# Set attention and two dense layers on one core: x loaded once and transposed, h folded into its transpose, stage-2 scores turned in 32x32 squares and stacked by DMA

## The diff under test

x now arrives only in its transposed layout (128 rows, runs of 480 tokens), and TensorE makes the token rows that stage 1 needs; w_out1 is loaded between two groups of x. The weighted partial sums of h are added on VectorE, and three matmuls with a scaled fold matrix give h already transposed. The first chunk of stage 2 has a short path of its own; the other scores are turned by VectorE in 32x32 squares, normalised in seven groups spread over the iterations, turned again, and copied into the stack by 16 DMAs per chunk. From the 22nd tile on, VectorE and no longer ScalarE writes the rounded copy of the first activation. The scores of stage 2 get a PSUM bank of their own, and the output of the second layer now has one bank where it had two; its copy at step 7 stands behind that step's gelu subtraction in VectorE's order.

```diff
-        H1_BANK, H2_BANK, Y_BANK, OUT_BANK = (0, 1), (2, 3), (4, 7), (5, 6)
+        S2_BANK, H2_BANK, Y_BANK, OUT_BANK = 6, (2, 3), (4, 7), 5
...
+            load_x(3)
             sp.dma_start(w_out1_sb[:, :], w_out1).then_inc(w_out1_loaded, 16)
+            load_x(4)
...
+                if exists(c):
+                    g = c // 4
+                    first = c * BLOCK - GROUPS2[g][0]
+                    sp.wait_ge(stack_turned, 2 * (g + 1))
+                    if c >= 2:
+                        sp.wait_ge(h1_ready, (c - 1) * TILES)
+                    for s in range(4):
+                        for q in range(QUARTERS):
+                            source = (hi_t, lo_t)[s // 2]
+                            sp.dma_start(a_stack[s * M:(s + 1) * M, c % 2, q * BLOCK:(q + 1) * BLOCK].bitcast(fp32),
+                                         source[q * M:(q + 1) * M, first:first + BLOCK]).then_inc(stack_loaded[c % 2], 16)
...
+            for k in range(2):
+                nc.tensor.matmul(ps[:, HT_BANK, 0:128], h_part[:, k, :], fold_r[:, :], start=(k == 0), stop=False)
+            pe.wait_ge(h_added, GROUPS - 2)
+            nc.tensor.matmul(ps[:, HT_BANK, 0:128], h_part[:, 2, :], fold_r[:, :], start=False, stop=True).then_inc(ht_folded, 1)
...
-                        out = ps[:, OUT_BANK[out_half], 0:TOK]
-                        if at(t, 0) and f % 4 == 0:
-                            pe.wait_ge(w2_ready, PIECES + f // 4 + 1)
-                        if f == 0 and (not isinstance(t, int) or t >= 2):
-                            pe.wait_ge(out_copied, t - 1)
+                        out = ps[:, OUT_BANK, 0:TOK]
+                        if t == 0 and f % 4 == 0:
+                            pe.wait_ge(w2_ready, PIECES + f // 4 + 1)
+                        if t >= 1 and f == 0:
+                            pe.wait_ge(out_copied, t)
...
-                    if p == STEP_STACK and exists(i + 1):
-                        turn_pack(i + 1, 1 - half)
...
+                        if n < HI_BY_ACT:
+                            nc.scalar.activation(leaky[:, p % DEPTH, :], h1, ACT.Prelu, alpha=SLOPE)
+                            nc.scalar.activation(relu_hi[:, p % DEPTH, :], h1, ACT.Prelu, alpha=SLOPE).then_inc(relu_ready, 1)
+                        else:
+                            nc.scalar.activation(leaky[:, p % DEPTH, :], h1, ACT.Prelu, alpha=SLOPE).then_inc(relu_ready, 1)
...
+                        if n >= HI_BY_ACT:
+                            nc.vector.tensor_copy(relu_hi[:, p % DEPTH, :], leaky[:, p % DEPTH, :]).then_inc(relu_hi_ready, 1)
+                            dve.wait_ge(relu_hi_ready, n - HI_BY_ACT + 1)
                         nc.vector.tensor_tensor(relu_lo[:, p % DEPTH, :], leaky[:, p % DEPTH, :],
                                                 relu_hi[:, p % DEPTH, :].bitcast(fp32), ALU.subtract).then_inc(relu_split, 1)
...
+                    t, f = behind(i - 1, p, LAG_IN2)
+                    if exists(t):
+                        dve.wait_ge(gelu_ready, t * TILES + f + 1)
+                        nc.vector.tensor_tensor(gelu_lo[:, f % DEPTH, :], gelu[:, f % DEPTH, :],
+                                                gelu_hi[:, f % DEPTH, :].bitcast(fp32), ALU.subtract).then_inc(gelu_split, 1)
                     if p == STEP_OUT and exists(i - 2):
-                        dve.wait_ge(out_ready, i - 1)
...
+                        nc.vector.tensor_copy(out_sb[:, t % 2, :], ps[:, OUT_BANK, 0:TOK]).then_inc(out_copied, 1)
+                    for g in range(GROUPS):
+                        prepare_scores(g, since(SCORES_AT[g], i, p))
+                        normalise(g, since(NORM_AT[g], i, p))
...
-                    if p == step_prepare(i) and exists(i + 1):
-                        prepare(i + 1)
```

More of the change, by code:

```diff
@@ L218, in exists, with since, stacks_before, h1_bank @@
         def exists(chunk):
[L219 to L257, removed]
+            return 0 <= chunk < CHUNKS
+        def since(begin, i, p):
+            return (i - begin[0]) * TILES + p - begin[1]
+        def stacks_before(c):
+            return (c + 1) // 2
+        def h1_bank(n):
+            return n % 4 if n < TILES + 4 else n % 2
+        def h1_before(n):
+            return max((k for k in range(max(0, n - 8), n) if h1_bank(k) == h1_bank(n)), default=None)
         block = ctx.enter_context(nc.Block())
@@ L262, in _, with load_x @@
         def _(sp):
+            def load_x(g):
+                sp.dma_start(x_t_q[:, :, tokens(g)], x_t_dram[:, :, tokens(g)]).then_inc(x_loaded[g], 16)
             sp.dma_start(inducing_sb[:, :], inducing_transposed).then_inc(ind_loaded, 16)
[L264 to L274, removed]
+            for q in range(QUARTERS):
+                sp.dma_start(x_t_q[:, q, tokens(0)], x_t_dram[:, q, tokens(0)]).then_inc(x_quarter_loaded[q], 16)
@@ L330, in _ @@
         def _(pe):
-            def turn_x(g):
-                first, end = GROUPS1[g]
-                if g in X_T_LOADED:
-                    return
-                if g not in BY_QUARTERS:
-                    pe.wait_ge(x_blk_loaded[g], 16)
-                n = turned_before(g)
-                for q in range(QUARTERS):
-                    if g in BY_QUARTERS:
-                        pe.wait_ge(x_quarter_loaded[g][q], 16)
-                    if n >= 1:
-                        pe.wait_ge((x_t_even, x_t_odd)[q % 2], 2 * (n - 1) + q // 2 + 1)
-                    for b in range(first, end):
-                        col = (b * QUARTERS + q) * C
-                        last = nc.tensor.transpose(ps[:, q, (b - first) * BLOCK:(b - first + 1) * BLOCK],
-                                                   x_blk[:, col:col + C], ident[0:BLOCK, 0:BLOCK])
-                    last.then_inc(x_turned, 1)
@@ L351, in s1, with turn_x @@
-            def s1(g):
-                if g in X_T_LOADED:
-                    pe.wait_ge(x_t_loaded[g], 16)
-                if g >= 1:
-                    pe.wait_ge(exp1_ready, g)
-                for q in range(QUARTERS):
-                    if g not in X_T_LOADED:
-                        pe.wait_ge((x_t_even, x_t_odd)[q % 2], 2 * turned_before(g) + q // 2 + 1)
-                    last = nc.tensor.matmul(ps[q * M:(q + 1) * M, S1_BANK, 0:n_tokens(GROUPS1[g])], inducing_sb[:, :],
-                                            x_t_q[:, q, tokens(GROUPS1[g])], start=True, stop=True)
+            def turn_x(g, q):
+                if g == 0:
+                    pe.wait_ge(x_quarter_loaded[q], 16)
+                elif q == 0:
+                    pe.wait_ge(x_loaded[g], 16)
+                k = g * QUARTERS + q
+                if k >= len(X_BANK):
+                    before = k - len(X_BANK)
+                    pe.wait_ge((x_even_copied, x_odd_copied)[before % 2], before // 2 + 1)
+                for j in range(n_blocks(g)):
+                    t = (GROUPS1[g][0] + j) * BLOCK
+                    last = nc.tensor.transpose(ps[0:BLOCK, X_BANK[k % len(X_BANK)], j * C:(j + 1) * C],
+                                               x_t_q[:, q, t:t + BLOCK], ident[:, :])
+                last.then_inc(x_turned, 1)
@@ L361, in s1 @@
+            def s1(g):
+                if g >= 1:
+                    pe.wait_ge(x_loaded[g], 16)
+                if g >= 2:
+                    pe.wait_ge(exp1_ready, g - 1)
+                for q in range(QUARTERS):
+                    last = nc.tensor.matmul(ps[q * M:(q + 1) * M, S1_BANK[g % 2], 0:n_tokens(g)], inducing_sb[:, :],
+                                            x_t_q[:, q, tokens(g)], start=True, stop=True)
                 last.then_inc(s1_ready, 1)
             def turn_p1(g):
-                first, end = GROUPS1[g]
@@ L365, in turn_p1 @@
                 pe.wait_ge(exp1_ready, g + 1)
-                for b in range(first, end):
-                    last = nc.tensor.transpose(ps[0:BLOCK, P1_BANK, (b - first) * 128:(b - first + 1) * 128],
-                                               scores_t[:, b * BLOCK:(b + 1) * BLOCK], ident[:, :])
+                if g >= 1:
+                    pe.wait_ge(p1_copied, g)
+                for j in range(n_blocks(g)):
+                    last = nc.tensor.transpose(ps[0:BLOCK, P1_BANK, j * 128:(j + 1) * 128],
+                                               scores_t[:, g % 2, j * BLOCK:(j + 1) * BLOCK], ident[:, :])
@@ L369, in turn_p1 @@
                 last.then_inc(p1_turned, 1)
             def partial_h(g):
-                first, end = GROUPS1[g]
-                if g not in BY_QUARTERS:
-                    pe.wait_ge(x_blk_loaded[g], 16)
                 pe.wait_ge(p1_copied, g + 1)
-                for b in range(first, end):
+                pe.wait_ge(x_even_copied, 2 * (g + 1))
+                pe.wait_ge(x_odd_copied, 2 * (g + 1))
+                if g == LAST - 1:
+                    pe.wait_ge(x_odd_copied, 2 * LAST + 1)
@@ L377, in partial_h @@
+                for j in range(n_blocks(g)):
```

(207 more changed lines are left out.)

542 lines of the change are left out of this document (243 added, 299 removed).

## What the kernel has to compute

```python
def mab(q, kv):                       # C = 128, scale = 1/sqrt(C)
    s = scale * (q @ kv.transpose(0, 2, 1))
    s = s - s.max(-1, keepdims=True)
    a = np.exp(s)
    a /= a.sum(-1, keepdims=True) + 1e-09
    return a @ kv
h = mab(I, x)                         # stage 1: I 32x128, x 12480x128, float32
x = mab(x, h)                         # stage 2: 32 scores for each token
h1 = x @ w_in1;  x = np.maximum(0.01 * h1, h1) @ w_out1            # 128 -> 2048 -> 128
h2 = x @ w_in2;  out = (h2 / (1 + np.exp(-1.702 * h2))) @ w_out2   # 128 -> 2048 -> 128
```

## Baseline

| | before |
|---|---|
| median of 3 runs | 1000.3 us (999.17 to 1000.55) |
| the profiled execution's own time / its span | 998.19 us / 996.4 us |
| PE busy, 4757 matmuls | 973.0 us (98% of the span) |
| ACT busy / DVE busy / POOL busy | 865.2 / 652.1 / 25.6 us |
| chain that ended last | PE 93%, DMA 3%, ACT 2%, DVE 1% |
| last piece of x_blk in the chain lands | 35.52 us |
| h_t copied (end of stage 1) | 53.43 us |
| first leaky activation of the dense part starts | 64.67 us |
| mean granted TensorE clock | 0.991 |

### Profiler output for the unedited kernel

How to read it: one execution, slowest core, us unless ns; L and a number is a source line. 1 busy time by engine, 2 the same in 40 slices (tenths; PEclk the granted TensorE clock), 3 DMA queues, 4 the chain that set the end, 5 groups by cost and what they waited for, 6 DMA issues and landing times.

```text
span 996.4 us, 12799 instructions
## 1 busy us (share of the span) xinstructions
PE 973.0 (98%) x4757; PEld 819.2 (82%) x4757; DVE 652.1 (65%) x1177; ACT 865.2 (87%) x1778; POOL 25.6 (3%) x38
## 2 busy tenths in 40 slices
PE   7689999999999999999999999999999999999998
PEld 4446888888888888888888888888888888888887
DVE  3277766667667666766766676676666667667654
ACT  3359999989999999999999999999999999999986
POOL 0080000000000000000000000000000000000000
PEclk9889999999999999999999999999999999999999
DMA  9700000000000000000000000000000000000000
GB/s 208 260 1 1 1 11 11 0 11 11 1 11 11 11 1 11 11 1 11 10 2 9 11 11 1 11 11 1 11 11 10 1 10 11 1 11 11 9 3 21
DMA packets 9689, 18.80 MB, mean 19 GB/s; under 512 B 835, under 2 KB 8515, under 8 KB 8635
## 3 DMA queue, kind: packets, MB, share of 16 engines
q1 hardware_dynamic: 9627, 17.98, 6.1%
HBM read 11.58 MB, written 6.39 MB: 18 GB/s over the span
## 4 chain that ended last, share of the span: by engine, by line
PE 93%; DMA 3%; ACT 2%; DVE 1%; SPq 1%; issue 0%; DVEq 0%
PE ps L539 9%; PE ps L519 9%; PE ps L518 9%; PE ps L541 9%; PE ps L517 9%; PE ps L540 9%; PE ps L474 9%; PE ps L476 9%; PE ps L475 9%; PE ps L490 9%; DMA x_blk<-x_blocks 3%; PE ps L452 1%; ACT leaky L611 1%; ACT relu_hi L612 1%; SPq L268 0%; PE ps L347 0%
## 5 line engine op out<-in xcount | busy, mean ns | idle before, releaser
L761 DVE TENSOR_TENSOR gelu_lo<-gelu,gelu_hi 128x480 fp32r<-128x480 f32 x416 | 273.7, 658 | 190.9 <-ACT gelu_hi L630 190.2
L740 DVE TENSOR_TENSOR relu_lo<-leaky,relu_hi 128x480 fp32r<-128x480 f32 x416 | 275.7, 663 | 104.6 <-ACT relu_hi L612 102.6
L629 ACT ACTIVATE gelu<-ps 128x480 f32<-128x480 f32 x416 | 240.0, 577 | 81.6 <-PE ps L541 80.1
L612 ACT ACTIVATE relu_hi<-ps 128x480 fp32r<-128x480 f32 x416 | 248.2, 597 | 0.0
L611 ACT ACTIVATE leaky<-ps 128x480 f32<-128x480 f32 x416 | 243.7, 586 | 1.3 <-PE ps L490 1.3
L630 ACT ACTIVATE gelu_hi<-ps 128x480 fp32r<-128x480 f32 x416 | 237.5, 571 | 0.0
L474 PE MATMUL ps<-relu_lo,w_out_hi 128*128 128x480 f32 x416 | 161.9, 389 | 0.5 <-DVE relu_lo L740 0.5
L539 PE MATMUL ps<-y_lo,w_in_hi 128*128 128x480 f32 x416 | 158.4, 381 | 0.4 <-ACT gelu_hi L630 0.4
L476 PE MATMUL ps<-relu_hi,w_out_hi 128*128 128x480 f32 x416 | 158.4, 381 | 0.0
L490 PE MATMUL ps<-a_stack,g_stack 128*128 128x480 f32 x416 | 158.0, 380 | 0.0
L475 PE MATMUL ps<-relu_hi,w_out_lo 128*128 128x480 f32 x416 | 158.0, 380 | 0.0
(11 more groups left out here) (85 smaller groups left out, 636.6 us busy)
## 6 DMA issues: line engine op xcount, KB each, us to landing
out_chunks<-out_sb SPq DMA_DIRECT2D x26, 240.0 KB, 2.0
x_blk<-x_blocks SPq DMA_DIRECT2D x4, 960.0 KB, 15.9
w_out_sb<-w_out SPq DMA_DIRECT2D x2, 1024.0 KB, 28.1
w_in_sb<-w_in SPq DMA_DIRECT2D x2, 1024.0 KB, 32.5
x_blk<-x_blocks SPq DMA_DIRECT2D x8, 240.0 KB, 5.4
x_t<-x_transposed SPq DMA_DIRECT2D x1, 960.0 KB, 22.4
x_blk<-x_blocks SPq DMA_DIRECT2D x1, 480.0 KB, 27.5
inducing_sb<-inducing_transposed SPq DMA_DIRECT2D x1, 16.0 KB, 1.8
```

Source lines behind the costliest of these rows:

```text
L612: nc.scalar.activation(relu_hi[:, p % DEPTH, :], h1, ACT.Prelu, alpha=SLOPE).then_inc(relu_ready, 1)
L740: nc.vector.tensor_tensor(relu_lo[:, p % DEPTH, :], leaky[:, p % DEPTH, :], relu_hi[:, p % DEPTH, :].bitcast(fp32), ALU.subtract).then_inc ...
L761: nc.vector.tensor_tensor(gelu_lo[:, f % DEPTH, :], gelu[:, f % DEPTH, :], gelu_hi[:, f % DEPTH, :].bitcast(fp32), ALU.subtract).then_inc( ...
```

## Expected

TensorE was taken as the bound from about 100 us to the end. From 1000.3 us, gains of 20, output stops of 41 and late copies of 2 gave 1023 us, range 1005 to 1036.

## Measured

Slower: a run takes 4.0% more time than it did.

The changed kernel took 1039.34 us (median of 4 runs, 1038.21 to 1039.68), beside 999.73 us for the kernel before (median of 4 runs): 1.0396 times as long, 95% interval 1.0378 to 1.0414. The direction was forecast, the size was not: +39.6 us instead of +23, outside the range of 1005 to 1036.

What follows compares the result with a forecast made beforehand.

Steps and rivals of the forecast that it cites:

- this chain: Output matmul waits for the copy behind the gelu subtraction (1.49, 0.57, 0.65): TensorE stops 1.65 us, 25 chunks, 41 us.
- The rival case: Copy finishes before TensorE reaches the new chunk; only gains remain, about 980 us; chance of faster by over 0.2%: 0.11.
- the late copies: Output copies on VectorE, which gets the rounding copy and squares, run late at some chunks: 2 us more.
- the start: Before the first gelu: 8 us gained up to the first leaky activation, 6 us from there to the first gelu.
- the fold and the copies: Before the first leaky activation: fourteen fold pieces (3.03 us) become three matmuls, a transpose and copies go; 8 us gained.
- 5 us of allowance: First leaky activation to first gelu: 20 us for 21 tiles at ScalarE's pace, 25 allowed, a gain of 6 us.
- The gains in the steady part: From about 100 us on: stack turning leaves TensorE, gaining 10 us; stage-2 score groups moving in give 4 us back.
- no turning of the stack: Turning of the stack leaves TensorE, 0.41 us in each of about 25 iterations, or 10 us gained.
- five score groups: Five groups of stage-2 scores, up to 0.94 us each, move into TensorE's steady part and cost 4 us.

## Review

### Why the prediction was wrong in size and right in direction

**The main cause.** TensorE stops once in every chunk after the first, because the second layer's output has one PSUM bank instead of two and VectorE copies it out behind the gelu subtraction of the same step. That subtraction waits for ScalarE, and ScalarE for the matmul that TensorE has just done. 25 stops of 1.77 us cost 44.3 us, more than the whole loss of 39.6. Put alone into the kernel before, this part made it 46.8 us slower; a second bank from chunk 9 on brought the changed kernel from 1039.3 to 1004.6 us; with one bank, an exchange of the two VectorE instructions brought it to 1013.5 us. The prediction named this chain and summed it from four rows of the kernel before to a stop of 1.65 us, 41 us in all: right in mechanism, 0.12 us a stop too low. Its terms (1.49, 0.57 and 0.65) give 2.71 us, where it went on with 2.75 and did not say what the rest is; 2.76 were measured. What it left out is that the second matmul after a stop starts 0.32 us behind the first instead of 0.22. The rival case, that the copy would be hidden, did not come.

A rule of the Trainium skill stands beside this: "PSUM — Partial Sum Buffer", section "Engine vs sequencer instructions", says that matmuls start and complete in program order. The traces agree: in each of the 25 stops the held matmul is the next to start, and in an ordinary one nothing starts on TensorE between 539.81 and 541.69 us, although the second input product behind the held matmul had its data.

**The step that failed most: the late copies.** The prediction allowed 2 us for copies that come late, and only because VectorE would have more to do; ScalarE's exponentials it put at nothing. The longer stops came to 10.6 us. The largest part, 6.9 us in iterations 5 and 10, was ScalarE: the exponentials of stage 2 now stand there, among gelus, and each of the two places costs two table loads of 1.28 us besides the exponentials, so that VectorE waits 2.7 us for ScalarE there, is then busy without a gap up to the copy, and does it late. With the places spread from two to five (and the start's 0.6 us won) the kernel took 1044.6 us, 5.2 more, and the long stops stood at all five places. VectorE's added work had 1.4 us, in iteration 3, where it had squares of two groups to work: with its 158 us of rounding given back to ScalarE that stop was almost an ordinary one (1.99 us between two matmul starts, 1.89 in an ordinary one), those in iterations 5 and 10 got longer, and the kernel took 1039.4 us, the same. The last 2.3 us are at the last chunk, where a step has only the six matmuls of the second layer, so that the stop is longer, and the clock fell behind it. In iterations 5 and 10 too TensorE's clock fell behind the stop.

The Trainium skill has the rule that was needed: "ScalarE: Activation LUTs", section "Table sets: the hidden batching unit", advises to batch activations by table set, and "What ACT_TABLE_LOAD costs" on the same page gives 1283 ns for a load. The traces agree with both: each load took 1283 ns, and the kernel with five places was the slower one. The page adds about 1.38 us of drain to each switch of table; no row here shows that: a load starts within 0.03 us of the end of the activation before it, and the next activation within 0.03 us of the end of the load.

**The second step that failed: the start.** The prediction said that the start would be 14 us shorter, 8 of it before the first leaky activation (from the fold and the copies) and 6 from there to the first gelu. The first was too little: it was 16.7 us in the profiled execution, in part because the prediction had left the loads as long as they were, and they got faster. In the windows of the traces the core moved 397 GB/s between 20 and 30 us with x in 128 rows, 257 GB/s before with x in 120 rows; all loads had ended by about 32 us, where x alone had taken until 35.5; and TensorE's waits for x fell from 13.0 us to 4.7. How much of the 16.7 us that is no run took apart, and the figure itself is of one execution: in two other kernels with the same start the first leaky activation came at 51.0 us instead of 47.9. The second had the wrong sign: 6.5 us longer, where 6 less were forecast. The prediction counted ScalarE's pace of 0.92 us a tile and 5 us of allowance. What ruled instead was a path that it had not costed: the second chunk's stack needs all scores of its group turned in squares, on a VectorE that also subtracts for each tile (until 64.98 us), then sixteen DMA issues at 0.63 us each on one queue (to 74.5) and a landing of 1.8 us; TensorE waited 6.9 us for it, and then went on at the lower clock for 5 us. In all the start gave 10.2 us, not 14. The trace shows this path; with eight of the issues moved to ScalarE it shortened by 0.6 us only, since ScalarE was itself held by an exponential, so the price of the issues alone stays open.

**The gains in the steady part** were sized rightly: no turning of the stack gave 10.1 us (predicted 10), five score groups took 5.3 (predicted 4). They are real: with two output banks an iteration of the changed kernel takes 34.87 us against 35.26 before.

So 44.3 + 10.6 - 10.2 - 10.1 + 5.3, and 1.3 that is not assigned, make the 41.1 us between the two spans; the prediction had 41 + 2 - 14 - 10 + 4 = 23. By the spans the sum missed by 18 us: 9 from the late copies, 4 from the start, 3 from the stops, 1 from the score groups and 1 that is not assigned. Without any stops the changed kernel would take about 984 us (an estimate: 1039.3 less 44.3 and 10.6); this was not run.

### What to carry to other kernels

When a change gives up the second buffer of something that the bounding engine writes, look for what frees the first one, and count the instructions that stand ahead of that in its engine's queue: here the copy stood behind one that waited for the newest result of the very engine it held up, so the wait came back in every chunk, with VectorE's added work and with 158 us less of it. Freeing a busy engine gains nothing while a chain of dependent steps, not its load, sets the pace. Before work is spread into idle time, look at what each visit costs: an exponential between gelus costs two table loads, and sixteen small DMAs cost sixteen issues in a row.

### What the runs showed of the hardware that was not expected

A stop of TensorE can cost more than its length, and its length alone does not tell when. The windows of the changed kernel (us, busy PE, PEld, DVE, ACT, POOL, then the granted clock, DMA share, GB/s) for a stretch with an ordinary stop, for the matmuls behind the stop of iteration 3, for the stop of iteration 5 with what follows it, and for the last one:

```profile
500.00:538.00 38.00, 36.49 (x168) 31.16 (x167) 28.31 (x53) 25.22 (x51) 0.00 (x0) 1.00 0.05 14
165.30:168.00 2.70, 2.70 (x13) 2.35 (x14) 1.51 (x4) 1.12 (x3) 0.00 (x0) 1.00 0.25 91
240.50:246.50 6.00, 4.43 (x13) 3.77 (x14) 3.10 (x6) 1.76 (x4) 0.00 (x0) 0.72 0.17 54
1010.00:1017.00 7.00, 4.62 (x15) 3.52 (x14) 2.29 (x4) 2.54 (x6) 0.00 (x0) 0.76 0.09 35
```

With 1.9 us between two matmul starts the granted clock stayed at 1.00 (2.4 GHz). After 3.0 us in iteration 5 and 2.75 us at the last chunk it fell, and matmuls that followed started 0.40 us apart instead of 0.22, at the lower level of 1.2 GHz, as these rows around the stop of iteration 5 show:

```profile
239.06 0.37 PE L437 MATMUL ps<-a_stack,g_stack 128*128 128x480 f32 x1
242.07 0.72 PE L455 MATMUL ps<-gelu_lo,w_out_hi 128*128 128x480 f32 x1 [2.64 <-DVE out_sb L740]
242.59 0.60 PE L456 MATMUL ps<-gelu_hi,w_out_lo 128*128 128x480 f32 x1
242.99 0.60 PE L457 MATMUL ps<-gelu_hi,w_out_hi 128*128 128x480 f32 x1
```

The same happened behind the wait of 6.9 us that ended at 76.34 us. But behind the stop of iteration 3, 3.25 us between two starts, the clock stayed at 1.00; in the kernel with the exponentials at five places it stayed there behind two stops of 3.9 us; and in the kernel that copies before it subtracts it fell behind one of 2.44 us. What decides between them no run here shows. With the second output bank from chunk 9 on the stop at the last chunk and the slow matmuls behind it were gone.

The loads were the other surprise. The windows of 20 to 30 us, before and after:

```profile
20.00:30.00 10.00, 7.34 (x108) 4.63 (x106) 2.94 (x6) 4.27 (x9) 0.00 (x0) 1.00 1.03 257
```

```profile
20.00:30.00 10.00, 10.00 (x162) 7.38 (x160) 4.70 (x9) 5.21 (x12) 8.45 (x10) 1.00 1.00 397
```

The DMA engines are as busy in both and move half as much again, although the runs got shorter (480 tokens, 1920 bytes, where most of x came in runs of 8 KB). The rows went from 120 to 128 at the same time. The trace of the kernel before speaks for the rows: from 36 to 45 us, when x had landed and only the weights were left, in 128 rows and runs of 8 KB, it moved 380 GB/s. So 128 rows came with 380 to 397 GB/s in long runs and in short ones. No run changed the rows alone, so this is not shown by experiment.
